# Softmax attention over channels and two gated layers on one core: q and k whole in SBUF, v between the halves of w_in1, a weight change spread over groups, smaller pieces for GpSimd

## The edit

q and k get a place of their own for each load, so their loads wait for nothing. SP loads two quarters of w_in1 after the split scores are summed, then v, then the other two; w_out1 after all scores. GpSimd forms the four sums of x of step 0, the last three of its low parts, and now both parts of w_out1 and w_out2, one chunk of 128 at a time; its w_in splits come in two pieces of 512 and 384 columns. The first block of w_in1 is combined and split straight from PSUM; the fourth fold group moves into group 0. wr0 to wr3 move, so that v's buffer is free after half of the w_in1 splits. w_in2 comes in 8 units of 256 columns through two half-sized buffers (wu), combined two units ahead and split (ScalarE) three groups before use. TensorE waits for each x part by itself. `aside` now has one small operation per place, by a running number k; `stage_y` is shared by ScalarE and VectorE; both gates of C21 and C22 come first in a VectorE group, and place 2 lies between `gate(C11)` and `gate(C12)`.

```diff
-wr = [at(kb, f"wr{i}", [P, 8, HALF], F32) for i, kb in enumerate((188, 196, 132, 180))]
...
-qk = at(0, "qk", [P, QK_SLOTS, 2, QK_TILES, C], F32)
+wr = [at(kb, f"wr{i}", [P, 8, HALF], F32) for i, kb in enumerate((180, 180, 172, 132))]
+wu = [at(kb, f"wu{i}", [P, 8, P], F32) for i, kb in enumerate((180, 184))]
+qk_places = [(56 + 2 * t) if t < 15 else 2 * (t - 15) if t < 43 else 116 if t == 43 else 86 for t, n in loads]
+qk = [at(kb, f"qk{c}", [P, 2, n, C], F32) for c, (kb, (t, n)) in enumerate(zip(qk_places, loads))]
...
-fold_bank = [[bank_b, bank_c], [bank_a[:, :], bank_e[:, :]], [acc[:, 1, 0], acc[:, 1, 1]],
+fold_bank = [[acc[:, 0, 0], acc[:, 0, 1]], [bank_b, bank_c], [acc[:, 1, 0], acc[:, 1, 1]],
              [acc[:, 0, 0], acc[:, 0, 1]]]
...
-    def load_wr(g):
-        sp.dma_start(wr[3][:, 0:4, :].rearrange("p (m h) f -> p m (h f)", m=KC), w_in2_rows[g]).then_inc(wr_loaded, 16)
-
-    def load_wo_raw(h):
+    def load_wu(u):
+        for m in range(KC):
+            sp.dma_start(wu[u % 2][:, 2 * m:2 * m + 2, :], w_in2_rows[u // 2, u % 2, m]).then_inc(wu_loaded[u % 2], 16)
+
...
     for c, (t, n) in enumerate(loads):
-        slot = c % QK_SLOTS
-        if c >= QK_SLOTS:
-            was = c - QK_SLOTS
-            if was in split_loads:
-                sp.wait_ge(qk_lo_ready, split_loads.index(was) + 1)
-            else:
-                sp.wait_ge(scored, order.index(was) + 1)
-            sp.wait_ge(squared, squares_of[was])
-        sp.dma_start(qk[:, slot, 0, 0:n, :], q_tiles[:, t:t + n, :]).then_inc(qk_loaded[slot], 16)
-        sp.dma_start(qk[:, slot, 1, 0:n, :], k_tiles[:, t:t + n, :]).then_inc(qk_loaded[slot], 16)
+        sp.dma_start(qk[c][:, 0], q_tiles[:, t:t + n, :]).then_inc(qk_loaded[c], 16)
+        sp.dma_start(qk[c][:, 1], k_tiles[:, t:t + n, :]).then_inc(qk_loaded[c], 16)
     sp.dma_start(tau_sb[:, :], tau.to_broadcast([P, 1])).then_inc(tau_loaded, 16)
-    load_v(0)
+    sp.wait_ge(scored, max(order.index(c) + 1 for c in split_loads))
     for g in range(QUARTERS):
+        if g == 2:
+            load_v(0)
         sp.dma_start(w_in1_raw[:, g], w_in1_rows[g]).then_inc(w_in1_loaded[g], 16)
+    sp.wait_ge(scored, len(loads))
+    sp.wait_ge(squared, len(squares))
     sp.dma_start(w_out1_raw[:, :, :], w_out1_rows).then_inc(w_out1_loaded, 16)
-    sp.wait_ge(wi_lo_ready, GROUPS)
+    sp.wait_ge(wi_lo_ready, 8)
     load_v(1)
     for s in range(PAIRS - 2):
         sp.wait_ge(v_turned, 4 * (s + 2))
         load_v(s + 2)
         store_y1(s)
     sp.wait_ge(v_turned, 4 * PAIRS)
-    load_wr(0)
+    load_wu(0)
+    load_wu(1)
     load_wo_raw(0)
     sp.wait_ge(x_lo_ready, COMBOS * PAIRS)
...
+    for u in range(GROUPS):
+        if u + 2 < GROUPS:
+            sp.wait_ge(wi_lo_ready, 2 * (GROUPS + u + 1))
+            load_wu(u + 2)
...
-        sp.wait_ge(wo_lo_ready, GROUPS + 2 * g + 1)
-        load_wo_raw(2 * g + 1)
+        if u + 1 < GROUPS:
+            sp.wait_ge(wo_lo_ready, NF + 2 * (u + 1))
+            load_wo_raw(u + 1)
...
-    for g in range(QUARTERS):
+    def w_in1_low(g):
...
+    w_in1_low(0)
+    w_in1_low(1)
+    pool.wait_ge(v_turned, 4)
+    for i, (a, b) in enumerate(((0, 1), (2, 4), (2, 0), (3, 5))):
+        if i in (1, 3):
+            pool.wait_ge(x_combined, i // 2 + 1)
+        nc.gpsimd.tensor_tensor(xr[:, 4 + i, :], xr[:, a, :], xr[:, b, :], ALU.subtract).then_inc(x_combined, 1)
+    w_in1_low(2)
+    w_in1_low(3)
+    for i in range(X_POOL, COMBOS):
+        pool.wait_ge(x_hi_ready, i + 1)
+        pool.wait_ge(x_lo_ready, i)
+        nc.gpsimd.tensor_tensor(xs_lo[0][:, i, :], xr[:, RAW[i], :], xs_hi[0][:, i, :].bitcast(F32),
+                                ALU.subtract).then_inc(x_lo_ready, 1)
+
+    def split_wo1(at_):
+        f = wo1_order[at_]
+        pool.wait_ge(w_out1_loaded, 16)
+        nc.gpsimd.tensor_copy(wo_hi[:, f, :], w_out1_raw[:, f, :]).then_inc(wo_hi_ready, 1)
+        pool.wait_ge(wo_hi_ready, at_ + 1)
         nc.gpsimd.tensor_tensor(wo_lo[:, f, :], w_out1_raw[:, f, :], wo_hi[:, f, :].bitcast(F32),
                                 ALU.subtract).then_inc(wo_lo_ready, 1)
...
+    for u in range(2, GROUPS):
+        if u % 2 == 0:
+            for at_ in range(2 * u - 4, 2 * u):
+                split_wo1(at_)
+        wi_low(wr[u // 2][:, :, u % 2 * P:(u % 2 + 1) * P], u, u - 1)
+    for at_ in range(NF - 4, NF):
+        split_wo1(at_)
+
+    def combine_w2(u):
+        raw = wu[u % 2]
+        pool.wait_ge(wu_loaded[u % 2], 32 * (u // 2 + 1))
+        if u >= 2:
+            pool.wait_ge(wi_lo_ready, 2 * (GROUPS + u - 1))
...
+    combine_w2(0)
+    combine_w2(1)
+    for u in range(GROUPS):
+        for at_ in (2 * u, 2 * u + 1):
+            split_wo2(at_)
+        wi_low(wu[u % 2], GROUPS + u, GROUPS - 2 + u + 1)
+        if u + 2 < GROUPS:
+            combine_w2(u + 2)
...
+            pe.wait_ge(wi_lo_ready, 4)
+        elif s % PAIRS == 0:
+            pe.wait_ge(wi_lo_ready, 2 * (s // PAIRS * GROUPS + g + 1))
+        inputs(B11)
         if G > 0:
...
             contract(C11, 1, G - 1)
             pe.wait_ge(p5_ready, G)
+        inputs(T1)
         product(bank_e, S1, T1, G, True).then_inc(p5_made, 1)
+        if G == 0:
+            fold(QUARTERS - 1, 0)
+        inputs(T2)
...
     nc.scalar.activation(early_root[:, :], ones[:, 0:1], ACT.Sqrt)
+    for g in range(2):
+        split_w_in1(g)
     act.wait_ge(norm_step, 2)
...
-    act.wait_ge(scored, max(order.index(c) + 1 for c in split_loads))
-    for g in range(2):
-        split_w_in1(g)
+    split_w_in1(2)
     for m in range(KC):
...
-    split_w_in1(2)
+    split_w_in1(3)
...
-    split_w_in1(3)
     for i in range(COMBOS):
         split_x(0, i)
 
+    halves = [fold_bank[0][m].rearrange("p (h f) -> p h f", h=2) for m in range(KC)]
+    act.wait_ge(inv_sum_ready, KC + 1)
+    act.wait_ge(fold_made, 1)
+    nc.scalar.activation(wr[0][:, 0, :], halves[0][:, 0, :], ACT.Copy, scale=inv_sum[:, 0:1]).then_inc(a21_kept, 1)
+    nc.scalar.activation(wi_hi[:, 0, A11, :], halves[0][:, 1, :], ACT.Copy,
+                         scale=inv_sum[:, 0:1]).then_inc(w0_hi_ready, 1)
...
+    def split_wi2(u):
+        g, cols = u // 2, slice(u % 2 * P, (u % 2 + 1) * P)
+        act.wait_ge(w2_combined, 4 * (u + 1))
+        act.wait_ge(hid_made[C21], GROUPS * MOVE + u + 1)
+        nc.scalar.activation(wi_hi[:, g, :, cols], wu[u % 2][:, 1:8, :], ACT.Copy).then_inc(wi_hi_ready, 1)
...
-                stage_y(s - 1, 0, 0)
-                stage_y(s - 1, 0, 1)
-            if g == 1 and early:
-                stage_y(s - 1, 1, 0)
-                stage_y(s - 1, 1, 1)
+            if k == 0:
+                stage_y(s - 1, 0)
+            if k == 2:
+                stage_y(s - 1, 1)
         if s + 1 < STEPS:
-            first = 5 if s == 0 else 1 if s == MOVE else 2
-            per = 3 if s == 0 else 2
-            if g >= first:
-                i0 = (g - first) * per
-                mine = range(i0, min(i0 + per, COMBOS))
-                for i in mine:
-                    if (i - i0 < (per + 1) // 2) == early:
-                        split_x(s + 1, i)
-        move = G - (GROUPS * MOVE + 2)
-        if 0 <= move < GROUPS and early:
-            split_wi2(move // 2, move % 2)
-        if 1 <= move < GROUPS + 1 and not early:
-            split_wo2(move - 1)
+            i = k - (9 if s == 0 else 3 if s == MOVE else 6)
+            if 0 <= i < COMBOS:
+                split_x(s + 1, i)
+        u = G - (GROUPS * MOVE + 5)
+        if 0 <= u < GROUPS and not late:
+            split_wi2(u)
...
-        aside(G, True)
+        for late in range(2):
+            aside(G, late)
         make_ramp(C12, G)
         make_ramp(C22, G)
         split_gated(C11, G)
         split_gated(C12, G)
-        aside(G, False)
         make_ramp(C21, G)
...
-    turn_v(0, 0, 0)
...
-    turn_v(0, 0, 1)
+    turn_v(0, 0, 0)
...
-    turn_v(0, 1, 0)
-    turn_v(0, 1, 1)
+    turn_v(0, 0, 1)
...
-    combine_x(0, 0)
-    combine_x(0, 1)
+    turn_v(0, 1, 0)
     for m in range(KC):
         dve.wait_ge(exps_ready, m + 1)
         nc.vector.tensor_scalar(row_sum[:, m:m + 1], row_sum[:, m:m + 1], 1e-9, None, ALU.add) \
             .then_inc(sum_guarded, 1)
-    combine_x(0, 2)
...
+    dve.wait_ge(inv_sum_ready, KC)
+    nc.vector.tensor_scalar(minus_inv[:, :], inv_sum[:, 0:1], -1.0, None, ALU.mult).then_inc(inv_sum_ready, 1)
+    turn_v(0, 1, 1)
...
-    combine_x(0, 3)
-    for i in range(COMBOS):
+    for i in range(X_POOL):
         split_x(0, i)
...
+    dve.wait_ge(inv_sum_ready, KC + 1)
+    dve.wait_ge(a21_kept, 1)
+    dve.wait_ge(fold_made, 2)
+    combine_w0(4, halves[1][:, 0, :], inv_sum[:, 1:2], ALU.add, 0)
+    dve.wait_ge(w0_hi_ready, 1)
+    combine_w0(6, halves[0][:, 1, :], inv_sum[:, 0:1], ALU.subtract, 0)
+    dve.wait_ge(w0_combined, 1)
+    combine_w0(5, halves[0][:, 1, :], minus_inv[:, 0:1], ALU.add, 4)
+    dve.wait_ge(w0_combined, 3)
+    dve.wait_ge(w0_hi_ready, 2)
```

(54 more changed lines are left out.)

303 lines of the change are left out of this document (144 added, 159 removed).

## The computation

```
qn, kn = q / (norm over tokens + 1e-6), the same for k      # q, k, v: 6016 x 256
a = softmax_rows(kn.T @ qn / tau)                           # 256 x 256
x = v @ a
h = x @ w_in1;  y = (h * clip(h + 3, 0, 6) / 6) @ w_out1    # 256 -> 2048 -> 256
h = y @ w_in2;  out = relu(h)**2 @ w_out2                   # 256 -> 2048 -> 256
```

## The kernel as it stood

| | |
|---|---|
| median of 3 runs | 1093.16 us (1091.33 to 1093.49) |
| profiled execution | 1090.39 us, span 1088.6 us, mean granted TensorE clock 0.991 |
| busy | PE 96%, PE weight loads 79%, DVE 72%, ACT 62%, POOL 9% of the span |
| chain that ended last | PE 79%, DVE 7%, issue 4%, ACT 4%, POOL 2%, DMA 2% |

### Profiler output for the unedited kernel

One profiled execution on the slowest core, in us unless ns is written; L12 is line 12 of the kernel. 1 busy time (PEld: TensorE's weight loads), 2 busy tenths in 40 slices (PEclk: granted clock), 3 DMA queues, 4 the chain that ended last, 5 costly groups with the idle time before them and its releaser, 6 DMA issues.

```text
span 1088.6 us, 13394 instructions
## 1 busy us (share of the span) xinstructions
PE 1047.4 (96%) x4624; PEld 862.6 (79%) x4624; DVE 787.3 (72%) x1204; ACT 675.5 (62%) x1146; POOL 92.9 (9%) x62
## 2 busy tenths in 40 slices
PE   8978899999999999999988999999999999999997
PEld 7856677788788788788876788788788788788896
DVE  5997677767777876777756776876876876776665
ACT  6756466666666666666756665665665565566553
POOL 3335100000000000100244100000000000000000
PEclk9989999999999999999999999999999999999999
DMA  9900302001101101010121100003003002100101
GB/s 351 295 1 1 71 8 62 17 1 53 25 1 45 29 1 39 30 39 25 38 85 40 53 10 30 1 1 78 1 1 78 1 1 73 39 1 1 39 1 34
DMA packets 65571, 46.21 MB, mean 42 GB/s; under 512 B 50912, under 2 KB 56544, under 8 KB 65504
## 3 DMA queue, kind: packets, MB, share of 16 engines
q1 hardware_dynamic: 65504, 45.36, 14.1%
HBM read 33.03 MB, written 12.32 MB: 42 GB/s over the span
## 4 chain that ended last, share of the span: by engine, by line
PE 79%; DVE 7%; issue 4%; ACT 4%; POOL 2%; DMA 2%; SPq 1%; DVEq 0%; ACTq 0%; POOLq 0%
PE acc L466 13%; PE acc L470 13%; PE acc L467 13%; PE bank_bc L443 8%; PE bank_bc L445 7%; PE bank_bc L444 7%; PE bank_a L443 3%; PE acc L413 3%; PE bank_a L444 3%; PE bank_a L445 3%; ACT gated_hi L648 2%; PE bank_e L444 1%; PE bank_e L443 1%; PE bank_e L445 1%; DVE xs_lo L742 1%
## 5 line engine op out<-in xcount | busy, mean ns | idle before, releaser
L848 DVE TENSOR_TENSOR gated_lo<-gated,gated_hi 128x512 fp32r<-128x512 f32 (+1 forms) x384 | 264.2, 689 | 110.8 <-ACT gated_hi L648 109.5
L466 PE MATMUL acc<-gated_hi,wo_lo 128*128 128x512 f32 (+1 forms) x768 | 298.0, 388 | 6.6 <-ACT gated_hi L648 3.6
L470 PE MATMUL acc<-gated_lo,wo_hi 128*128 128x512 f32 (+1 forms) x768 | 297.3, 387 | 0.9 <-DVE gated_lo L848 0.9
L467 PE MATMUL acc<-gated_hi,wo_hi 128*128 128x512 f32 (+1 forms) x768 | 296.9, 387 | 0.0
L648 ACT ACTIVATE gated_hi<-gated 128x512 fp32r<-128x512 f32 (+1 forms) x384 | 236.3, 616 | 30.6 <-PE acc L470 29.9
L466 PEld LDWEIGHTS acc<-gated_hi,wo_lo 128*128 128x128 f32 x768 | 144.9, 189 | 37.3 <-issue 5.2
L443 PE MATMUL bank_bc<-xs_hi,wi_hi 128*128 128x512 f32 (+1 forms) x384 | 154.7, 403 | 18.6 <-DVE h L865 9.5
L470 PEld LDWEIGHTS acc<-gated_lo,wo_hi 128*128 128x128 f32 x768 | 144.8, 189 | 30.4 <-DVE gated_lo L848 3.3
L467 PEld LDWEIGHTS acc<-gated_hi,wo_hi 128*128 128x128 f32 x768 | 145.0, 189 | 26.9
L445 PE MATMUL bank_bc<-xs_hi,wi_lo 128*128 128x512 f32 (+1 forms) x384 | 148.8, 387 | 0.0
L444 PE MATMUL bank_bc<-xs_lo,wi_hi 128*128 128x512 f32 (+1 forms) x384 | 148.7, 387 | 0.0
(11 more groups left out here) (124 smaller groups left out, 1291.4 us busy)
## 6 DMA issues: line engine op xcount, KB each, us to landing
qk<-q_dram SPq DMA_DIRECT2D x10, 512.0 KB, 11.2
qk<-k_dram SPq DMA_DIRECT2D x10, 512.0 KB, 12.9
v_raw<-v_dram SPq DMA_DIRECT2D x40, 128.0 KB, 3.3
y_dram<-y_sb SPq DMA_DIRECT2D x10, 512.0 KB, 2.6
xr<-y_dram SPq DMA_DIRECT2D x10, 512.0 KB, 4.7
out_dram<-out_sb SPq DMA_DIRECT2D x40, 128.0 KB, 2.7
w_in_raw<-w_in_dram SPq DMA_DIRECT2D x4, 512.0 KB, 6.8
w_out_raw<-w_out_dram SPq DMA_DIRECT2D x1, 2048.0 KB, 14.1
```

Source lines behind the costliest of these rows:

```text
L466: nc.tensor.matmul(to, wo_lo[:, f, cols], gated_hi[:, tile, 0:n], start=(upper and g == 0), stop=False)
L467: nc.tensor.matmul(to, wo_hi[:, f, cols], gated_hi[:, tile, 0:n], start=False, stop=False)
L470: mm = nc.tensor.matmul(to, wo_hi[:, f, cols], gated_lo[:, tile, 0:n], start=False, stop=(not upper and g == GROUPS - 1))
L848: nc.vector.tensor_tensor(gated_lo[:, tile, 0:n], gated[:, tile, 0:n], gated_hi[:, tile, 0:n].bitcast(F32), ALU.subtract) \
```

## Forecast, written ahead of the run

TensorE, busy 96%, bounds the kernel; some 50 us are idle, 39 in step 0 and the weight change. Gains 0 + 11 + 7 + 0.5 + 10.5 = 29 us from 1090.39 give 1061.4, with offset 1062 us; range 1051 to 1077.

## Measured

New time over old: 0.9699, so faster.

The changed kernel takes **1059.68 us** (median of four runs, 1058.55 to 1059.90); the kernel before, in runs on the same chip, 1092.35 us (1091.33 to 1093.49). The ratio is 0.9699, 95% interval 0.9682 to 0.9715. The forecast was 1062. The profiled execution took 1058.55 us with a span of 1056.3, so 2.25 us lie around it; its mean granted TensorE clock was 0.996 of full speed (0.991 in the profile before).

A forecast was written before the change was run, and what follows sets the result against it.

The forecast's parts named there:

- Part 6: Steady steps: one small VectorE operation per place fits its idle time; 7 us gained, bounds 0 and 10.
- Part 7: Weight change: two half-sized buffers remove ScalarE's three waits for GpSimd's combine; 10.5 us gained, bounds 5 and 13.5.
- likeliest case: Whole kernel: the forecast itself, 1062 us, own range 1056 to 1068, chance 0.52.
- Parts 2 and 3: Prelude: v's later load and GpSimd's combines leave the first product's start unchanged; 0, bounds 1.5 gained to 3 lost.
- part 2: Prelude: v, loaded between w_in1's halves, is there at 50.5 us; the fold starts at 58.9, 1.4 us later.
- Part 4: Step 0: shorter group intervals, 88.6 us for 100.1; 11 us gained, bounds 5 and 16.
- Part 5: Step 0: GpSimd's 16 added copies of w_out1 end near 110 us, costing nothing by 8 us.
- other side: Rival, ten steps: small operations reach TensorE, 45 us lost and part 6 gains nothing; 1115 us, chance 0.05.
- GpSimd meets VectorE: Rival, step 0 and weight change: lock waits cost 1 us a group, not 0.5; 1074 us, chance 0.16.

## Afterwards

### Why the prediction was right

- **Size and sign.** 29 us of span were forecast, 32.3 came. The profiled execution was forecast at 1061.4 and took 1058.55; the forecast added 1.4 us of offset between it and the median (1062.8, put down as 1062), and the median lies 1.1 above it. But the sum has no term for TensorE's clock, and by the rows above some 4 of the 32.3 us are clock; the waits that it prices gave 28, for 29. That they came so near is luck in part: in step 0 they gave 4 us less than said and the prelude 1.8 less, parts 6 and 7 together 5 more. The likeliest case's own range, 1056 to 1068, holds the result.
- **Parts 2 and 3 (prelude, forecast 0): 1.8 lost**, a term mis-sized within its bounds (+1.5 to -3). SP began v's issues at 41.62, 1.1 us earlier than part 2 had it, but from there to v's first turn it took 10.4 us and not 7.8: the eight issues alone took 7.72, where in the trace before they took 5.25. So the turn ran at 52.05 and not near 51, and the attention was 5.5 us late, not 4.6. The third quarter of w_in1, queued behind v's issues and split ahead of the exponentials, has no term at all; in this profile it came 0.4 us after v's own chain. GpSimd's four combinations took 6.42 us and not 5.2. The folds began at 60.80 (58.9), the third group of them at 68.36 (65.6), the first product at 71.81 (69 to 71), so less was given back than said. What the forecast did not see either is that two more things would be late without v: ScalarE's root, queued behind w_in1's splits, and the operations on the norms beside GpSimd. Before the experiments I priced v's delay alone at 6 to 7 us; taking it away gave 1.0, and with the other two and the changed order of the splits 6.3.
- **Part 4 (step 0, forecast 11): 10.9.** Group by group: 12.38 (12.0), 14.33 (13.2), groups 2 and 3 21.55 (21.2), groups 4 to 7 41.0 (42.2). The sum is right in part by luck. Some 4.1 us of it are the clock, 1.4 of them in each of groups 0, 1 and 3. Net of the clock, group 0 became 1.2 us longer (it took in the two folds), group 1 won nothing, groups 2 and 3 won 5.2 and groups 4 to 7 2.9. Part 4 gave group 1 a gain of 2.5 from the pieces; it was 1.3, all of it clock. The run with whole pieces shows that without the smaller ones it would have been 2 to 3 us *worse* than before, with the copies of w_out1 now on GpSimd: the pieces pay for work that the change itself adds. By the runs that undo each, the early load of v saves 4.4 us of waiting, the pieces 3.0.
- **Part 5 (copies on GpSimd, forecast done near 110):** done at 115.7, ScalarE's first piece of step 1 follows without a wait. The copy of 256, unpriced in the trace before, took 0.39 to 0.86 us in step 0, 0.68 on average: near the 0.73 taken, but no copy costs that. GpSimd and VectorE, kernel after:
```profile
101.63 0.86 POOL L365 CAST wo_hi<-w_out_raw 128x256 fp32r<-128x256 f32 x1
...
103.25 0.40 POOL L365 CAST wo_hi<-w_out_raw 128x256 fp32r<-128x256 f32 x1
...
101.51 0.72 DVE L903 TENSOR_TENSOR gated_lo<-gated,gated_hi 128x512 fp32r<-128x512 f32 x1
```
  Of the 32 copies the 12 that begin with no VectorE operation under way that reads two tensors in SBUF take 0.39 to 0.42 us; the 20 that begin beside one take 0.59 to 0.96. The Trainium skill (GPSIMD Engine Reference, Engine selection) calls one-input operations there roughly line-rate. This trace bears out that they are the cheaper ones: the subtraction of the same size, with two inputs, takes 0.73 at its shortest, the undisturbed copy 0.40.
- **Part 6 (forecast 7): 10.6, mis-sized to the safe side.** All of the steady steps are at the floor. The one place that was to miss its slack, ahead of seed_u4, does not: seed_u4 (L915) still idles 0.20 us with a turn of v right ahead of it. VectorE, kernel after, rows that answer to the earlier trace rows:
```profile
274.75 0.70 DVE L743 STREAM_TRANSPOSE xr<-v_raw 128x512 f32<-128x512 f32 x1
275.65 0.70 DVE L915 TENSOR_TENSOR bank_bc<-bank_bc,p_sb 128x512 f32<-128x512 f32 x1 [0.20 <-PE bank_bc L487]
...
278.89 0.69 DVE L772 TENSOR_TENSOR xr<-xr 128x512 f32<-128x512 f32 x1
279.77 0.69 DVE L893 SCALAR_TENSOR_TENSOR gated<-gated,bank_bc 128x512 f32<-128x512 f32 x1 [0.20 <-ACT gated L685]
```
  Of the idle times of the earlier trace rows the 0.80 us ahead of gate C12 (L893) are now 0.20, and add_22 (at 277.69) starts without any, where it had 0.74: the operations were paid out of them, as part 6 said. The reason that I gave for *which* places are free was not needed, though; the run with the old places is as fast there. The floor is also a matter of the clock: neither kernel had a slow stretch in the steady steps, so these gains are waits.
- **Part 7 (weight change, forecast 10.5): 12.1.** 3.6 us of excess are left, 3.0 of them in the one interval of 13.20, and it is what part 7 named as next, VectorE against GpSimd. But part 7 credited the gain to the three waits of ScalarE. The run on the kernel before took these waits away and won nothing, so taking them away does not by itself give the gain: the number held, the reason given for it did not. What the change does there is three things at once (two buffers, smaller pieces, one operation per place); with whole pieces step 6 was 1.25 us longer. How the rest of the 12.1 divides between the second buffer and the spread of x's operations was not tried and stays open.
- **The rivals.** The *other side*, small operations reaching TensorE, is refuted by the 8 steady steps at the floor. *GpSimd meets VectorE* is real as a mechanism and small in the sum: 14.33 in group 1 and the one interval. The forecast named the rule of the Trainium skill (SBUF — State Buffer, Who interferes with whom) for operations with two SBUF inputs; the trace agrees in the run with whole pieces, where the loser ends with the winner. The same section counts a VectorE operation of one SBUF input in its two-port mode too, which the forecast left aside. The rows agree with that as well: the operations stretched to 2.30 to 2.44 us in the prelude have one tensor input from SBUF.

### What to carry to other kernels

When two engines can lock each other out, a queue order costs by the longest instruction on the other side, not by its own: put the short links of a serial chain (a root, an operation on two columns) ahead of the bulk work that unlocks the other engine, and cut the bulk work small. A wait that a view shows at the end of a chain says where lateness arrives, not what it is worth: move it in a cheap run before you build a second buffer for it. Before you credit a gain to a wait, look whether the granted clock was the same on both sides. Before reordering one engine's work to cover a load, look where the queue that issues the load stands at that moment.

### What was not expected of the hardware

- A VectorE operation on 128 x 2 elements took 2.32 us (2.30 in another run) beside a GpSimd subtraction of 1024 columns that takes 2.36 us alone; with GpSimd still the operation takes 0.22. The length of the stretched operation says nothing of its own size.
- GpSimd is slowed too. Of x's four combinations of 512 in the kernel after, the first took 1.27 us, with ScalarE at work on x and VectorE on an operation that reads one tensor from PSUM; the other three took 1.66 to 1.74, beside VectorE's subtractions of x, which read two from SBUF. By these rows it is VectorE's work, not ScalarE's, that slows it.
- The load of the table for the exponential took 1.28 us on ScalarE, in front of the exponentials.
- TensorE's granted clock fell to half during or just behind some of its waits, not behind all, so one execution of a kernel can have a slow stretch of matmuls that another lacks. In step 0 one such stretch cost an estimated 1.4 to 1.8 us.
